# Two of eight experts' weights are split in the first expert slots instead of the attention

## The diff under test

Experts 0 to 5 are split in the attention, one piece a chunk in all 24 chunks (before, eight chunks had two). The eight pieces of experts 6 and 7 go through three new buffers: two are split before slot 0, and one in each of slots 0 to 5; each is stored in the next slot, and the first load for slots 6 and 7 waits for the stores that a slot of that number could need. For that every expert gets at least one slot (a threshold of -1). The dense layer's pieces begin at slot 6. The heads are laid out so that one run of the x store holds two heads. The gate's sum and reciprocal come after the routing on VectorE. The numbers of the semaphore that counts VectorE's routing steps follow.

```diff
-    NP = 4 * E
+    EA = 6
+    NP = 4 * EA
+    NL = 4 * (E - EA)
+    LB = 3
+            l_stage = sbm("l_stage", [P, LB, PC])
+            l_parts = sbm("l_parts", [P, LB, 2, PC], F16)
-            cut.append(cut[-1] + (2 if c >= NC - IB or c in range(IB, NC - IB, IB) else 1))
+            cut.append(min(cut[-1] + 1, NP))
+        LATE_FIRST, LATE = 2, NL - 2
+        late_in = lambda j: range(LATE_FIRST + j, min(LATE_FIRST + j + 1, NL))
+        late_of = lambda j, b: len(range(b, 4 * max(min(j, E - 1) + 1 - EA, 0), LB))
-        x_v = x_dram.rearrange("(s b) m -> s (b m)", b=B).rearrange("s (g j d) -> j s g d", j=HQ, d=D)
+        x_v = x_dram.rearrange("(s b) (j e) -> j s b e", b=B, j=HQ)
...
             def load_weights(j, layer):
+                for b in range(LB if layer == 0 else 0):
+                    if late_of(j, b):
+                        sp.wait_ge(late_store[b], 16 * late_of(j, b))
...
-                    act.dma_start(x_v[j, c * C:(c + 1) * C], Y_sb[rows(j), c % 2]).then_inc(x_store[c % 2], 16)
+                    act.dma_start(x_v[j, c * C:(c + 1) * C], Y_sb[rows(j), c % 2].rearrange("t (b g) d -> t b (g d)", b=B)).then_inc(x_store[c % 2], 16)
...
+            def load_late(i):
+                if i >= LB:
+                    act.wait_ge(late_lo, i - LB + 1)
+                e_, layer, begin = w_piece(NP + i)
+                act.dma_start(l_stage[:, i % LB], (w1, w2)[layer][e_, :, begin:begin + PC]).then_inc(late_load[i % LB], 16)
+
+            def split_late(i):
+                act.wait_ge(late_load[i % LB], 16 * (i // LB + 1))
+                if i >= LB:
+                    act.wait_ge(late_store[i % LB], 16 * (i // LB))
+                act.mul(l_parts[:, i % LB, 0], l_stage[:, i % LB], SW).then_inc(late_hi, 1)
+
+            def store_late(i):
+                act.wait_ge(late_lo, i + 1)
+                e_, layer, begin = w_piece(NP + i)
+                act.dma_start(w16_v[e_, layer][:, :, begin:begin + PC], l_parts[:, i % LB]).then_inc(late_store[i % LB], 16)
+                if i + LB < NL:
+                    load_late(i + LB)
...
-            load_piece(0)
+            for i in range(LB):
+                load_late(i)
             act.wait_ge(rt_dve, 4)
             act.activation(expd[:], shifted[:], ACT.Exp).then_inc(exp_done, 1)
+            for i in range(LATE_FIRST):
+                split_late(i)
+            for i in range(LATE_FIRST):
+                store_late(i)
             cast_x(0)
             for j in range(SLOTS):
...
+                    if h == 0:
+                        for i in late_in(j - 1) if j else ():
+                            store_late(i)
                     act.activation(hT[:, j % 2, 0, h * 512:(h + 1) * 512], bank[2 + h + 2 * (j % 2)][:], ACT.Relu).then_inc(h_hi, 1)
+                for i in late_in(j):
+                    split_late(i)
                 act.wait_ge(l2_mm, j + 1)
...
-                if j % 3 == 2 and j // 3 < NFP:
-                    split_piece(j // 3)
-                if j % 3 == 0 and 0 < j // 3 < NFP:
-                    load_piece(j // 3)
+                if j >= LATE and (j - LATE) % 3 == 2 and (j - LATE) // 3 < NFP:
+                    split_piece((j - LATE) // 3)
+                if j >= LATE and (j - LATE) % 3 == 0 and (j - LATE) // 3 < NFP:
+                    load_piece((j - LATE) // 3)
...
+            dve.memset(thr[:, 0:1], -1.0).then_inc(rt_dve, 1)
...
+            def split_late(i):
+                dve.wait_ge(late_hi, i + 1)
+                dve.scalar_tensor_tensor(out=l_parts[:, i % LB, 1], in0=l_stage[:, i % LB], scalar=SW, in1=l_parts[:, i % LB, 0],
+                                         op0=ALU.mult, op1=ALU.subtract).then_inc(late_lo, 1)
+
+            for i in range(LATE_FIRST):
+                split_late(i)
             cast_x(0)
...
+                for i in late_in(j):
+                    split_late(i)
...
-    heads = lambda a: a.reshape(B, H // HQ, HQ // 2, 2, NC, C, D)
+    heads = lambda a: a.reshape(B, HQ // 2, 2, H // HQ, NC, C, D)
```

More of the change, by code:

```diff
@@ L183, in build @@
         halved = sem("halved")
+        thr_made = sem("thr_made")
         l_copied, slots_ready = sem("l_copied"), sem("slots_ready")
+        gate_step = sem("gate_step")
         gate_ready, pos_ready, token_ready = sem("gate_ready"), sem("pos_ready"), sem("token_ready")
@@ L191, in build @@
         f_hi, f_lo = sem("f_hi"), sem("f_lo")
+        late_load, late_store = sems("late_load", LB), sems("late_store", LB)
+        late_hi, late_lo = sem("late_hi"), sem("late_lo")
         xg_first = sems("xg_first", BT)
@@ L464, in _ @@
             pe.matmul(bank[1][:, 0:NT * E], ones16[:], flat, start=True, stop=True).then_inc(rt_pe, 1)
-            pe.wait_ge(rt_dve, 33)
+            pe.wait_ge(rt_dve, 31)
             for i in range(NT):
@@ L895, in _ @@
             dve.tensor_scalar(rev[:], iota[:, 0:E], -1.0, float(E), ALU.mult, ALU.add).then_inc(rt_dve, 1)
-            dve.tensor_scalar(thr[:], iota[:, 0:NT], float(P), None, ALU.mult).then_inc(rt_dve, 1)
+            dve.tensor_scalar(thr[:], iota[:, 0:NT], float(P), None, ALU.mult).then_inc(thr_made, 1)
+            dve.wait_ge(thr_made, 1)
+            dve.memset(thr[:, 0:1], -1.0).then_inc(rt_dve, 1)
             dve.wait_ge(logits_mm, NT)
@@ L909, in _ @@
             dve.tensor_tensor(onehot[:], first[:], wide(pos[:], TE, 2), ALU.is_equal).then_inc(rt_dve, 1)
[L910 to L915, removed]
             dve.wait_ge(rt_pe, 2)
             dve.tensor_copy(tot[:], bank[1][:, 0:NT * E].rearrange("p (n e) -> p e n", n=NT)).then_inc(rt_dve, 1)
-            dve.wait_ge(rt_dve, 10)
+            dve.wait_ge(rt_dve, 8)
@@ L919, in _ @@
             dve.wait_ge(rt_pool, 2)
             dve.tensor_tensor_scan(fl(inc), fl(keep), fl(tot), 0.0, ALU.mult, ALU.add).then_inc(rt_dve, 1)
-            dve.wait_ge(rt_dve, 11)
+            dve.wait_ge(rt_dve, 9)
             dve.tensor_tensor(before[:].rearrange("p n e -> p e n"), inc[:], tot[:], ALU.subtract).then_inc(rt_dve, 1)
             dve.tensor_tensor(cmp[:], inc[:, :, NT - 1:NT].to_broadcast(ET), wide(thr[:], ET, 1), ALU.is_gt).then_inc(rt_dve, 1)
+            dve.wait_ge(rt_dve, 11)
@@ L924, in _ @@
+            dve.tensor_reduce(slots_of[:], cmp[:], AX_X, ALU.add).then_inc(rt_dve, 1)
+            dve.wait_ge(rt_dve, 12)
+            dve.tensor_tensor_scan(slot_end[:], ones[:, 0:E], slots_of[:], 0.0, ALU.mult, ALU.add).then_inc(rt_dve, 1)
             dve.wait_ge(rt_dve, 13)
-            dve.tensor_reduce(slots_of[:], cmp[:], AX_X, ALU.add).then_inc(rt_dve, 1)
-            dve.wait_ge(rt_dve, 14)
-            dve.tensor_tensor_scan(slot_end[:], ones[:, 0:E], slots_of[:], 0.0, ALU.mult, ALU.add).then_inc(rt_dve, 1)
@@ L928, in _ @@
-            dve.wait_ge(rt_dve, 15)
             dve.tensor_tensor(slot_start[:], slot_end[:], slots_of[:], ALU.subtract).then_inc(rt_dve, 1)
             dve.tensor_tensor(cmp2[:], wide(jota, SE, 2), wide(slot_end[:], SE, 1), ALU.is_ge).then_inc(rt_dve, 1)
+            dve.wait_ge(rt_dve, 15)
+            dve.tensor_reduce(slot_e[:], cmp2[:], AX_X, ALU.add).then_inc(rt_dve, 1)
+            dve.wait_ge(rt_dve, 16)
+            dve.tensor_scalar(slot_e[:], slot_e[:], float(E - 1), None, ALU.min).then_inc(rt_dve, 1)
@@ L931, in _ @@
             dve.wait_ge(rt_dve, 17)
[L932 to L935, removed]
             dve.tensor_copy(slot_ei[:], slot_e[:])
@@ L938, in _ @@
             dve.tensor_tensor(before[:], before[:], bank[0][:, 0:NT * E].rearrange("p (n e) -> p n e", n=NT), ALU.add).then_inc(rt_dve, 1)
-            dve.wait_ge(rt_dve, 20)
+            dve.wait_ge(rt_dve, 18)
             dve.scalar_tensor_tensor(out=before[:], in0=wide(slot_start[:], TE, 1), scalar=float(P), in1=before[:],
                                      op0=ALU.mult, op1=ALU.add).then_inc(rt_dve, 1)
+            dve.wait_ge(rt_dve, 19)
+            dve.tensor_tensor(before[:], before[:], onehot[:], ALU.mult).then_inc(rt_dve, 1)
+            dve.wait_ge(rt_dve, 20)
+            dve.tensor_reduce(pos[:], before[:], AX_X, ALU.add).then_inc(rt_dve, 1)
             dve.wait_ge(rt_dve, 21)
[L943 to L946, removed]
             dve.tensor_copy(pos_i[:], pos[:]).then_inc(pos_ready, 1)
             dve.tensor_scalar(at_row[:], pos[:], 1.0 / P, -(P - 1) / (2 * P), ALU.mult, ALU.add).then_inc(rt_dve, 1)
-            dve.wait_ge(rt_dve, 24)
+            dve.wait_ge(rt_dve, 22)
             dve.tensor_scalar(at_slot[:], at_row[:], ROUND, None, ALU.add).then_inc(rt_dve, 1)
+            dve.wait_ge(rt_dve, 23)
+            dve.tensor_scalar(at_slot[:], at_slot[:], -ROUND, None, ALU.add).then_inc(rt_dve, 2)
             dve.wait_ge(rt_dve, 25)
-            dve.tensor_scalar(at_slot[:], at_slot[:], -ROUND, None, ALU.add).then_inc(rt_dve, 2)
-            dve.wait_ge(rt_dve, 27)
             dve.scalar_tensor_tensor(out=at_row[:], in0=at_slot[:], scalar=-float(P), in1=pos[:], op0=ALU.mult, op1=ALU.add).then_inc(rt_dve, 1)
```

(20 more changed lines are left out.)

## The program it belongs to

```python
for t in range(S):                      # attention, per batch and head
    y[:, :, t] = einsum('bhd,bhde->bhe', q[:, :, t], state)
    v_old = einsum('bhde,bhd->bhe', state, kt)
    state = state + bt * einsum('bhd,bhe->bhde', kt, vt - v_old)
x = y.transpose(0, 2, 1, 3).reshape(B * S, H * D)

logits = x @ w_gate                     # one expert for each token
expert_idx = argmax(logits, axis=1)
gate_w = softmax(logits)[arange(N), expert_idx]
for e in range(E):
    out[mask_e] = gate_w[mask_e] * (relu(x[mask_e] @ w1[e]) @ w2[e])

h = out @ w_in                          # dense layer
result = (h * sigmoid(h)) @ w_out
```

## The kernel as it stood

| what | us |
| --- | --- |
| median of three runs (1073.62 to 1076.58) | 1073.87 |
| the profiled execution | 1072.64 |
| its span | 1070.9 |
| first chunk's start to last transposed rows, about | 50 to 376 |
| routing and first gather | 376.0 to 400.3 |
| slots | 400.3 to 676 |
| dense layer | 676 to 1071 |
| one half piece on VectorE (L815, mean) | 0.946 |
| one half piece on ScalarE (L607, mean) | 0.843 |
| gate sum and add on the chain of waits (L911, L913) | 0.36 + 0.19 |

### One profiled run, no edit

The page is one execution under the profiler, slowest core; times in us unless marked ns, Lnnn a source line. Parts: engine busy times, 40 slices in busy tenths (PEclk is TensorE's granted clock), DMA queues, the critical chain, the costliest instruction groups (busy, mean ns, idle before and its releaser), DMA issues.

```text
span 1070.9 us, 33266 instructions
## 1 busy us (share of the span) xinstructions
PE 911.5 (85%) x14555; PEld 650.3 (61%) x14555; DVE 490.3 (46%) x1022; ACT 319.6 (30%) x560; POOL 62.4 (6%) x78
## 2 busy tenths in 40 slices
PE   4277778777777639999999999699999999999998
PEld 4176667666666628777777788344645546465564
DVE  3997777777774161222222222366243351623400
ACT  1213232233333212322332222355243241513300
POOL 1000000000000011101110100410000100000000
PEclk9976555566566559999999999899999999999999
DMA  9858878686759655878886570310010100000000
GB/s 211 207 160 228 250 204 250 179 251 179 224 169 282 197 185 192 318 288 289 315 310 202 207 251 24 96 30 1 19 41 8 52 1 23 8 16 15 8 23 30
DMA packets 121808, 159.17 MB, mean 149 GB/s; under 512 B 36976, under 2 KB 96368, under 8 KB 121280
## 3 DMA queue, kind: packets, MB, share of 16 engines
q1 hardware_dynamic: 86560, 129.12, 38.5%
q10 hardware_dynamic: 31584, 17.11, 5.9%
q0 software_dynamic: 3520, 10.82, 3.6%
HBM read 163.49 MB, written 40.70 MB: 191 GB/s over the span
## 4 chain that ended last, share of the span: by engine, by line
PE 71%; DVE 9%; DMA 8%; issue 7%; SPq 3%; ACT 2%; ACTq 0%; POOL 0%; DVEq 0%
PE bank L537 18%; PE s_bank L552 12%; PE s_bank L506 10%; PE bank L495 7%; PE bank L552 6%; DMA W<-w_parts 4%; PE bank L373 3%; PE bank L361 2%; PE s_bank L395 2%; PE bank L429 2%; PE bank L406 2%; PE bank L410 2%; PE bank L384 2%; DVE prod L799 2%; DVE T_inst L802 2%
## 5 line engine op out<-in xcount | busy, mean ns | idle before, releaser
L537 PE MATMUL bank<-xT,WI 128*128 128x512 f16 x864 | 189.8, 381 | 1.1 <-DVE xT L1006 1.1
L537 PEld LDWEIGHTS bank<-xT,WI 128*128 128x128 f16 x864 | 83.7, 98 | 104.7 <-DVE g L1015 4.6
L506 PE MATMUL s_bank<-W,hT 128*128 128x384 f16 x744 | 126.0, 326 | 10.3 <-DVE hT L989 8.6
L495 PE MATMUL bank<-xsT,W 128*128 128x128 f16 x2232 | 131.3, 220 | 2.6 <-issue 2.2
L495 PEld LDWEIGHTS bank<-xsT,W 128*128 128x128 f16 x2232 | 128.5, 99 | 3.8 <-issue 2.6
L552 PE MATMUL s_bank<-WO,gT 128*128 128x384 f16 x768 | 126.9, 326 | 0.0
L506 PEld LDWEIGHTS s_bank<-W,hT 128*128 128x128 f16 x744 | 71.1, 98 | 56.2 <-issue 8.9
L552 PEld LDWEIGHTS s_bank<-WO,gT 128*128 128x128 f16 x768 | 75.1, 98 | 49.0
L1017 DVE TENSOR_TENSOR gT<-g,gT 128x512 f16<-128x512 f32 x96 | 66.4, 692 | 65.7 <-ACT gT L717 65.7
L717 ACT CAST gT<-g 128x512 f16<-128x512 f32 x96 | 59.3, 618 | 83.2 <-DVE g L1015 83.2
L1015 DVE TENSOR_TENSOR g<-bank,sig 128x512 f32<-128x512 f32 x96 | 65.6, 683 | 32.6 <-ACT sig L713 32.6
(11 more groups left out here) (134 smaller groups left out, 869.2 us busy)
## 6 DMA issues: line engine op xcount, KB each, us to landing
W<-w_parts SPq DMA_DIRECT2D x248, 384.0 KB
stage<-in_w SPq DMA_DIRECT2D x128, 192.0 KB, 3.8
w_parts<-parts SPq DMA_DIRECT2D x128, 192.0 KB, 3.5
KQ<-in_kq SPq DMA_DIRECT2D x48, 192.0 KB, 5.6
KV<-in_kv SPq DMA_DIRECT2D x24, 384.0 KB, 6.0
y_sorted<-ys ACTq DMA_DIRECT2D x31, 192.0 KB, 4.4
x_rows<-Y_sb ACTq DMA_DIRECT2D x96, 48.0 KB, 3.6
x_homes<-x_rows SPq DMA_DIRECT2D x24, 192.0 KB, 4.5
```

Source lines behind the costliest of these rows:

```text
L495: m = pe.matmul(b[:, f_ * P:(f_ + 1) * P], w1h(j % NW, pw)[:, kd, fi * P:(fi + 1) * P], xsT[:, j % 2, px, kd * P:(kd + 1) * P], start=(kd ...
L506: m = pe.matmul(b[:, 0:DM], hT[:, j % 2, ph, fi * P:(fi + 1) * P], w2h(j % NW, pw)[:, fi, :], start=(fi == 0 and t == 0), stop=(fi == KF - ...
L537: m = pe.matmul(bank[2 + t % 3][:], wi(pw)[:, kd, fi * P:(fi + 1) * P], xT[:, n % 2, px, kd], start=(kd == 0 and i == 0), stop=(kd == KD - ...
```

## On the chip

The edit cost 1.1% of the run time.

Four runs of the changed kernel took 1080.43 to 1091.34 us, median 1086.60, beside a median of 1073.74 us for the kernel before. The ratio is 1.0110 with a 95% interval of 1.0057 to 1.0164. The profiled execution, 1080.43 us with a span of 1078.7 us, is the fastest of the four and lies 6.2 us under their median, so the trace shows less of the loss than the medians do.

What follows compares the result with a forecast made beforehand. TensorE was taken to set the attention's pace, with the slots' weight loads already at the edge. 14 us won in the attention and 9 us lost in the slots made minus 5 us: 1069 us, between 1052 and 1086.

Steps and rivals of the forecast that it cites:

- The attention wins 14 us: Attention: moving eight pieces out, with the x store and gate changes, was to win 14 us together.
- shorter waits for the rows read back: Attention: TensorE waited 9.9 us for rows read back; 5 us of that was counted as won.
- waits without a named cause and for the clock: Attention: 20.4 and 19.8 us of unexplained issue waits; an estimated 7 us of issue and clock won with less queue traffic.
- Taking the gate's sum out of the routing: Routing chain: the gate's 0.6 us leaves it; with the shorter x store this was to give 2 us.
- The wider x store: Attention: wider runs of x halve the store's descriptors; with the gate's 0.6 us this was to give 2 us.
- The wait for the last late store costs 5 us: Slot 7: its first load waits for the last late piece, landing some 6.5 us into slot 6; starts about 5 us late.
- the 4 us for the weights: Slot 7: 4 us were allowed for 1.57 MB of weights after the last late piece lands.
- More traffic beside slot 1 and the first pair costs 3 us: Slots: added traffic beside slot 1 and the first pair of new experts' weight loads was to cost 3 us.
- The splits fit beside the second layer: Slots: the pieces' splits fall into the second layer's four microseconds, where ScalarE and VectorE have room.
- the issues before slot 0 cost 1.4 us: Before slot 0: two stores and two loads issued ahead of the first cast were to cost 1.4 us.
- The strongest case named against the forecast: Whole kernel: issue does not move, 7 us won; late pieces hold weight loads 18 us, giving 1085 us; slower had chance 0.34.

## Review

### Why the prediction was wrong

The kernel was forecast to become 5 us faster, from 14 us won in the attention and 9 us lost in the expert slots. It became slower by 1.1%, which is 11.8 us of 1073.74. Two terms failed. The traffic of the moved pieces beside the slots' own, put at 3 us, measured 8.8 us, and the 14 us won show in the traces of the attention but only as 7.4 us in the timed runs. The slots' part was less than half of what it cost, 9 us against 19.2 us by the same ratios.

The main cause of the outcome is the traffic of the moved pieces, 12.6 MB of loads and stores in the stretch where the slots' own weights already fill the DMA queues, together with the wait that the slots need for the last of these pieces (the moved pieces are called late below). Three variants of the changed kernel, each timed against the kernel before, show the parts. Without any late pieces the ratio was 0.9931 (0.9895 to 0.9968). With the late pieces' issues, splits and semaphores but only 64 of 1536 columns moved, it was 0.9969 (0.9944 to 0.9993). With the full moves, but no slot waiting for their stores, it was 1.0051 (1.0012 to 1.0091). With the wait as well, the change itself, it was 1.0110 (1.0057 to 1.0164). The traffic thus costs 0.82%, or 8.8 us, the wait 0.59%, or 6.3 us, and the remaining work of the late pieces 0.38%, or 4.1 us, by ratios; the kernel without them is 7.4 us faster than before. -7.4 + 4.1 + 8.8 + 6.3 gives the 11.8 us. Only the traffic's two intervals lie apart; those of the wait and of the remaining work overlap. By the medians the same four steps are -6.3, 1.9, 8.2 and 9.1 us.

- **The attention wins 14 us.** Right in the traces, about half in the timed runs. Its last logits product ended at 377.6 and 372.8 us in two traces with all 32 pieces, and between 357.3 and 368.4 us, 362.8 as the middle value, in six with 24. That is 12 us from the mean of the first two, 375.2, to that middle value. But without any late pieces the whole kernel was only 7.4 us faster (3.4 to 11.3). Single traces cannot settle the difference: the profiled executions of the change and of the kernel without the wait lie 6.2 and 6.5 us under the medians of their runs, which may flatter the attention, and two traces with the same slot code differ by 4.7 us. The grounds given were partly wrong: 5 us were to come from shorter waits for the rows read back, but these went from 9.9 to 11.7 us in all; in the last four chunks they fell, from 4.9 to 2.6 us, and elsewhere they grew. Of the 7 us counted for waits without a named cause and for the clock, two lines show 4.9: 40.2 us of such waits became 35.3. Taking the gate's sum out of the routing, counted with 0.6 us, shortened it by 0.1 us. Much of the gain in the trace came in the last four chunks, which lost one of their two pieces each: 59.3 us became 52.8 us. The wider x store is not shown to take part: alone it gave 0.9974 (0.9936 to 1.0012).
- **The wait for the last late store costs 5 us.** The wait was right, its size was not. SyncE stood 12.2 us at it, and the last store landed 6.3 us into slot 6, where 6.5 us was forecast. But slot 7 began 10.0 us late and not 5; by the prediction's own figures, 6.5 and 4 us against a slot of 8.3 us, it would even have been 2 us. The term that failed is the 4 us for the weights: the first of them were issued at 456.6 us and slot 7 began at 467.4 us, 10.8 us later, beside the dense layer's first piece of 1 MB and a gather. How the 10.8 us divide is not shown. Its first layer then ran at a granted clock of 0.76 and took 5.45 us for 4.18. Removing the wait alone brought back 0.5 to 0.6% of the time by the ratios, less than the 10.0 us: slot 8 then waited 3.2 us for its own weights, as it also did without any late pieces (3.15 us). Four runs with the wait and the old layout, 1081.83 to 1088.28 us, all lie above nine of the ten without it, 1068.37 to 1078.27 us.
- **More traffic beside slot 1 and the first pair costs 3 us.** The first pair are the weight loads for two new experts in a row. This is the step that failed most. It was taken as a little spill over a full queue and measured 8.8 us in the timed ratios; two traces with and without the bytes differ by 10.2 us from the last logits to the last slot's result (310.5 and 300.3). The sum looked only at the weights. It left out that the first gathers share the queues with the late loads, and that the clock can fall behind a wait. The last gather before the slots took 6.66 us instead of 3.61, and 4.35 us when the late pieces moved 64 columns; in all eight traces it took 6.04 to 7.56 us with the late bytes and 3.61 to 4.36 us without. Slot 4's second layer waited 3.38 us for weights, and the wait was followed by a stretch at a granted clock of 0.57, in which the layer took 7.03 us for 4.06: 3 us more, nearly as much as the wait itself. With the old layout the same wait, there 2.56 us, was followed by no drop, so this price is not paid each time.
- **The splits fit beside the second layer, and the issues before slot 0 cost 1.4 us.** About right in the trace. The late splits themselves hid; ScalarE's issue of a store and a load ahead of the relu held TensorE for 0.5 to 0.6 us in each of three slots. The issues before slot 0 cost nothing that shows: they ended at 384.6 us, and the transposes that the first cast waits for at 384.7 us. The timed ratios with and without this work, 0.9969 and 0.9931, leave the price of all this open between nothing and some 9 us, and the two traces differ by 0.7 us there.
- **The strongest case named against the forecast.** It had only 7 us won, because TensorE's waits without a named cause would not move, and 18 us lost to held weight loads of slots 1, 5, 7 and 8, giving 1085 us. The median was 1086.60 us, and the two sums of this case are close to the 7.4 us won and 19.2 us lost of the timed ratios. Its reasons fit less well: those waits did move, by 4.9 us in the trace, and the waits that cost most stood in slots 4 and 7 and at the first gathers.

That the gathers and the weight loads were held up by loads on another queue fits the Trainium skill, "DMA: Bandwidth & Descriptors", section "Queues, rings and completion order": each DMA engine takes turns, packet by packet, between the queues that have work for it. The traces agree that the queues share, with the gather at 6.66 us beside the late loads and 4.35 us without their bytes; the turns themselves no run here shows.

That some waits cost more than their own length agrees with the Trainium skill, "TensorE: Matmul & The Clock Gate", part 1: the throttled state is the default, and activity releases it. The rows show it with 0.57 after the 3.38 us wait and 1.00 from 440.5 us on; but a wait of 3.18 us in the kernel without the wait for stores was followed by 1.00 at once, and one of 2.03 us there by 0.71.

Splitting three pieces before slot 0 instead of two, so that the last late store goes out one slot earlier, moved the wait: the 10.0 us before slot 7 went away, and slot 1 waited 4.9 us for its weights instead, while from 390 to 409 us the late pieces' queue moved 4.34 MB and that of the weights 1.95 MB. The ratio of 1.0101 (1.0059 to 1.0143) leaves open whether time was gained. The sign that bytes are short, and not only order, is the kernel whose late pieces move 64 columns.

Left open: why 12 to 15 us in the traces of the attention come to 7.4 us in time, how the 4.1 us of the late pieces' remaining work divide, if they are real, what makes the attention's waits without a named cause, and when the clock falls behind a wait and when not.

### What to carry to other kernels

Work moved out of a stretch brings its bytes along: look at the receiving stretch in the DMA view, slice by slice, and at every transfer on the critical path there, the small gathers too, and not only at the engine slack. Where that stretch prefetches large weights just in time, a late landing can be paid twice, once as the wait and again at the clock that follows it: 3.4 us of waiting were followed by 3 us more in one trace here, and 3.2 us by nothing in another. A wait put into an in-order queue to guard one buffer also stops every load behind it: 12.2 us at such a wait became 10.0 us before a slot here.

### What was not expected of the hardware

A wait of 3.4 us on TensorE was followed by 7 us at a granted clock of 0.57, and one of 4.9 us by a first layer of 6.85 us at 0.58, while after a 10.0 us wait the clock was 0.76 and the layer took 5.45 us: the price after a wait did not grow with its length in these three cases. In the kernel without the wait for stores 3.18 us had no price at all, and 2.03 us were followed by a second layer of 5.74 us for 4.06 at 0.71. And 48 KB stores of x with runs twice as long, which alone took the packets under 512 B from 36976 to 24688, moved no time that ten runs could resolve.
